# A wait for the landing of the output stores at the end of GpSimd's program

### What is the reference?

```python
scores = scale * q @ k.T                       # 4 batches, 8 heads, 576 tokens, 64 wide
x = (scores * Dmat) @ v                        # Dmat: decay gamma ** (i - j) for i >= j
x = x.transpose(...).reshape(2304, 512)
e_idx = argmax(x @ w_gate)                     # one of 8 experts
x[t] = gate_w[t] * sigmoid(x @ w_output_gate)[t, e] * (relu(x[t] @ w1[e]) @ w2[e])
out = ((x @ w_a) * (x @ w_b)) @ w_out          # 2304 x 512, d_ff 1536
```

### What does the change do?

One line at the end of GpSimd's program: a wait until `out_stored` has reached 16 x 18, the value that SyncE waits for too.

```diff
@@ -904,6 +904,7 @@
             for pair in range(NP):
                 gather_gates(pair)
                 scatter(pair)
+            pool.wait_ge(out_stored, 16 * FT)
 
 
         @block.scalar
```

### Where does the old version spend its time?

The page is one execution under the profiler, slowest core; times in us unless marked ns, Lnnn a source line. Parts: engine busy times, 40 slices in busy tenths (PEclk is TensorE's granted clock), DMA queues, the critical chain, the costliest instruction groups (busy, mean ns, idle before and its releaser), DMA issues.

```text
span 767.8 us, 14714 instructions
## 1 busy us (share of the span) xinstructions
PE 753.4 (98%) x5368; PEld 702.0 (91%) x5370; DVE 481.4 (63%) x931; ACT 276.5 (36%) x501; POOL 76.3 (10%) x106
## 2 busy tenths in 40 slices
PE   9999989999999999999999999999999999999996
PEld 6888868999999999999899999999999999999994
DVE  5678886677576676666567777547654555544371
ACT  3554543465464554533132333211321221221021
POOL 2000022101101110100011100301110030111003
PEclk9999999999999999999999999999999999999999
DMA  9999837397788789697732767775444576444402
GB/s 174 235 229 252 227 110 225 107 366 265 253 310 288 238 299 313 209 352 280 304 130 78 264 260 292 294 291 203 155 188 152 191 258 236 170 173 172 171 1 82
DMA packets 116629, 168.81 MB, mean 220 GB/s; under 512 B 63980, under 2 KB 83471, under 8 KB 116559
## 3 DMA queue, kind: packets, MB, share of 16 engines
q1 hardware_dynamic: 111149, 156.90, 60.6%
q0 software_dynamic: 4176, 10.92, 4.4%
q10 hardware_dynamic: 1234, 0.07, 0.1%
HBM read 131.34 MB, written 36.54 MB: 219 GB/s over the span
## 4 chain that ended last, share of the span: by engine, by line
PE 91%; DVE 3%; SPq 2%; issue 1%; ACT 1%; DMA 1%; POOLq 0%; POOL 0%; DVEq 0%; ACTq 0%
PE pz L2113 34%; PE po L2138 19%; PE py L2058 14%; PE pu L2047 9%; PE pu L2029 3%; PE pscore L1802 2%; PE pout L1872 2%; PE pu L2037 2%; PE pq L1825 1%; SPq L583 1%; DMA k_in<-in_k_dram 1%; PE pk L1825 1%; PE pstate_bank L1858 1%; PE px L1999 1%; PE pq L1790 1%
## 5 line engine op out<-in xcount | busy, mean ns | idle before, releaser
L2113 PE MATMUL pz<-x_hi,w_hi 128*128 128x384 f32 x504 | 170.2, 338 | 0.2 <-DVE u L1661 0.2
L2113 PE MATMUL pz<-x_hi,w_lo 128*128 128x384 f32 x504 | 169.9, 337 | 0.0
L2113 PE MATMUL pz<-x_lo,w_hi 128*128 128x384 f32 x504 | 169.5, 336 | 0.0
L1661 DVE TENSOR_TENSOR u<-pz,p 128x384 f32<-128x384 f32 x72 | 40.1, 558 | 115.9 <-PE pz L2113 115.9
L2113 PEld LDWEIGHTS pz<-x_hi,w_hi 128*128 128x128 f32 x504 | 94.5, 188 | 3.2 <-DVE u L1661 0.6
L2113 PEld LDWEIGHTS pz<-x_lo,w_hi 128*128 128x128 f32 x504 | 94.7, 188 | 0.7
L2113 PEld LDWEIGHTS pz<-x_hi,w_lo 128*128 128x128 f32 x504 | 94.6, 188 | 0.0
L1084 ACT COPY p<-pz 128x384 f32<-128x384 f32 x36 | 17.3, 481 | 212.2 <-PE pz L2113 212.2
L2138 PE MATMUL po<-wo_hi,g_hi 128*128 128x512 f32 x216 | 84.2, 390 | 0.0
L2138 PE MATMUL po<-wo_hi,g_lo 128*128 128x512 f32 x216 | 84.2, 390 | 0.0
L2138 PE MATMUL po<-wo_lo,g_hi 128*128 128x512 f32 x216 | 84.1, 389 | 0.0
(11 more groups left out here) (266 smaller groups left out, 1313.4 us busy)
## 6 DMA issues: line engine op xcount, KB each, us to landing
land<-in_moe_w_dram SPq DMA_DIRECT2D x64, 512.0 KB, 7.6
w_hi<-bilinear_weights SPq DMA_DIRECT2D x31, 896.0 KB, 4.6
w_lo<-bilinear_weights SPq DMA_DIRECT2D x31, 896.0 KB, 6.9
bilinear_weights<-w_hi SPq DMA_DIRECT2D x12, 896.0 KB, 10.1
bilinear_weights<-w_lo SPq DMA_DIRECT2D x12, 896.0 KB, 11.3
wo_land<-in_moe_w_out_dram SPq DMA_DIRECT2D x18, 512.0 KB, 3.9
q_in<-in_q_dram SPq DMA_DIRECT2D x32, 128.0 KB, 3.2
k_in<-in_k_dram SPq DMA_DIRECT2D x32, 128.0 KB, 3.4
```

What stands on the lines that cost most here:

```text
L1661: nc.vector.tensor_tensor(dst, pz[n % 2][:, 0:T], more, ALU.add).then_inc(z_kept_dve, 1)
L2113: ins = nc.tensor.matmul(pz[n % 2][:, 0:T], w, m, start=(k in FRESH and j == 0 and i == 0), stop=(j == DH2 - 1 and i == 2), skip_group_che ...
```

### What were the times without the change?

| | |
|---|---|
| Time, median of 3 | 769.79 us (768.78 to 769.96) |
| The profiled execution's own time | 769.75 us |
| Its span in the trace | 767.8 us |
| Granted TensorE clock, share of full | 0.996 |
| TensorE busy (matmul) | 753.4 us, 98% |
| VectorE busy | 481.4 us, 63% |
| ScalarE busy | 276.5 us, 36% |
| GpSimd busy | 76.3 us, 10% |

### What was expected?

GpSimd's final drain was taken to bound the end; started at the landing, near 764.1 us, it would be short, with the barrier 0.2 to 0.6 us later: 769.8 - 3.0 = 766.8 us, range 766.0 to 771.8 us.

### What happened to the run time?

About level: a run takes 0.21% more time than it did.

| | before | after |
|---|---|---|
| Time, median of 22 runs | 769.02 us | 770.70 us (769.3 to 772.67) |
| Ratio after / before | | 1.0021, 95% interval 1.0014 to 1.0029 |
| The profiled execution's own time | 769.75 us | 772.67 us |
| Its span | 767.8 us | 770.7 us |
| Last scatter starts | 761.37 us | 762.33 us |

The kernel became slower by 0.21%, 1.6 us, with an interval of 1.1 to 2.2 us (the ratio's bounds times 769). The forecast was 766.8 us, 3.0 us faster.

What follows compares the result with a forecast made beforehand.

Steps and rivals of the forecast that it cites:

- That GpSimd's drain holds the end of the program: End of program: GpSimd's drain, 6.43 us from 761.1 to about 767.6 us, bounds the end, about 3.4 us after the landing.
- That the wait starts the drain at the landing: End of GpSimd's program: the added wait ends at about 764.1 us, so the drain starts there, not at 761.1 us.
- So I read the long one as work tied to transfers still under way, which should be short when all have landed: GpSimd's final drain: behind the landing the barrier follows after 0.2 to 0.6 us, and 3.2 us of 767.6 go.
- The other side: GpSimd's final drain: fixed price 5.2 us after indirect transfers, landed or not, wholly behind the landing; 771.5 us; slower chance 0.34.
- Its step of 1.7 us: End of span, if the drain's price is fixed: 764.1 + 5.2 = 769.3 us in place of 767.6 us.
- its base, 769.79 us: Whole kernel before the change: the time, written 769.8 us, from which the forecast took 3.0 us.

### Why was the prediction wrong?

Forecast were 766.8 us, 3.0 us faster; measured was a kernel slower by 1.6 us (770.70 against 769.02 us). Points in time below are microseconds from the start of each profiled execution's span.

**That GpSimd's drain holds the end of the program: right.** The last store lands near 764.1 us, yet the program before ends at 767.6 us, when that drain ends. With the drain left out and the wait kept, the program's events followed the landing by 0.3 us, and the time was 0.35% below the kernel before (767.3 against 769.85 us).

**That the wait starts the drain at the landing: right.** In the kernel before, the drain starts working when the last scatter's record ends, at 762.34 us. In the kernel after it starts at 765.2 us, where the last scatter had ended at 763.30 us. That is 1.9 us later, counted from the scatter.

**"So I read the long one as work tied to transfers still under way, which should be short when all have landed": this step failed.** The prediction rested on a drain of 173 ns at the program's head, where GpSimd had issued nothing. That row shows that a drain without transfers behind it is short. It does not show which property of the transfers makes one long, being in flight or having been issued at all. In the kernel before and in the kernel after it is the second. With all transfers landed the final drain still took 5.222 us. A second drain right behind such a one took 0.04 us. With 6, 12, 24 and 27 landed transfers since the last drain, drains took 0.546, 1.022, 2.002 and 2.282 us. With landed transfers the price is about 0.082 us for each that GpSimd has issued since its last drain, and the kernel has no drain between its first transfer and the end: 27 window gathers, 18 gate gathers and 18 scatters make 63.

**Main cause.** The kernel after is 0.21% slower, 1.6 us (1.1 to 2.2), because 5.22 us of drain work, which ran beside the last store's landing, was moved behind it. Nothing of the drain became shorter in return. The traces show the step as 1.9 us from the last scatter's start to the drain's end (6.2 to 8.1 us), and the interval holds it. The landing itself plays no part here beyond the delay: four small clears in place of the wait held the drain back until 763.9 us, and it took 5.222 us and ended 1.5 us later than in the kernel before, measured from the last scatter.

**The other side was priced right but for a wrong reason.** The prediction named a fixed price of 5.2 us once transfers have been issued, and 771.5 us; the median was 770.7 us. Its step of 1.7 us was right, and 0.8 us of the gap is its base, 769.79 us from 3 runs where 22 gave 769.02. The duration was right. Its being fixed was not: with the same wait and one more drain placed where GpSimd idles anyway, ahead of its last six scatters, the final drain took 0.546 us, and the time fell by 0.62%, 3.2 to 6.4 us (medians 765.28 against 769.4 us). From the last scatter's start to the end it took 2.7 us less. Where the rest came from stays open.

**What the rows already held.** The drain's record of 6.431 us began 0.24 us before the last scatter did, so its start was not the start of its work. Counted from the end of that scatter's record it left 5.22 us. Of these, 1.8 us passed before the landing and 3.4 us after it. Had it only waited for the landing, the 3.4 us would have had no reason; that remainder spoke for work of its own, and a wait then costs about 1.8 us and wins nothing.

The Trainium skill, "VectorE: DVE Perf Modes", section "The DRAIN you can't avoid", describes the drains around a program as about 12 ns, constant, on all five engines. Here that fits SyncE's (13 ns). GpSimd's took 40 ns with nothing issued since the drain before it and 5,222 ns with 63 transfers behind it, and in the kernel before the final drains of ScalarE, VectorE and TensorE took 721, 789 and 4,267 ns, as long as the work before them. The measurement decides.

The Trainium skill, "Perfetto Trace Analysis", section "DMA Instruction — SWDGE (GPSIMD)", says that the record of such a transfer ends when its descriptors are written, not when the data has moved. The trace agrees: a scatter's record takes 0.97 us, and the store lands 2.7 us after its start.

### What carries over to other kernels?

When an engine's last instruction is long and runs beside something, a wait put ahead of it can only save what it truly shares with that something; before giving it credit, ask whether its length is waiting or work. In kernels where GpSimd issues many transfers, count them: the drain at the end paid about 0.08 us for each here, and a drain in one of GpSimd's idle stretches took that work off the end. Such a drain needs an idle stretch longer than its count of transfers says while some are still in flight: it took 6.8 us from the last gather's record with 57 behind it. When a change acts on the last microseconds, compare the traces from a fixed event near the end, as the last scatter itself started up to 2.8 us apart in the profiled executions (760.11 to 762.87 us).

### What did the runs show of the hardware?

- The duration of GpSimd's drain grew with the transfers it had issued since its last drain, with all of them landed: 0.040 us for none, 0.546 for 6, 1.022 for 12, 2.002 for 24, 2.282 for 27, 5.222 for 63. Gathers of 2 KB rows and gathers of single numbers counted alike, and 27 transfers of 112 rows took longer (2.282 us) than 24 of 128 rows (2.002 us), which have more rows in all.
- The work can overlap with a transfer in flight. With 63 transfers behind it the drain took 5.22 us from the end of the last scatter's record while that store was still under way (kernel before), and 5.222 us from its own start when all had landed (kernel after).
- With transfers in flight a drain also ended behind the last landing, by more the more transfers it had: 0.3 us for 6, 1.2 us for 30, 2.5 us for 57 (715.0 to 716.3 us and 712.2 to 714.7 us for the last two). The line of the landed ones gives 0.55, 2.5 and 4.7 us, so about half of the work seems to start only at the landing. In the kernel before, half would be 2.6 us, and the drain ended 3.4 us behind the landing, so its whole work set the end there. This is read from three drains and no run isolated it.
- The record of a drain can begin before the last operation ahead of it does: 761.13 us against 761.37 us for the last scatter. Its own work is counted from the end of that operation.
